# Windowed attention with routed experts and an MLP on one core: one step per tile of all eight heads in place of two half-steps of four

## The diff under test

- One step handles a tile with all eight heads. Hardware loops in attention are gone: all 18 tiles and the steps behind them are written out.
- Scores: even and odd heads (array rows 0 to 63 and 64 to 127) are issued in turn and go to two PSUM banks, for both halves of the queries.
- Row sums: the value tiles get a 65th column of ones for each head; ScalarE's exponentials no longer accumulate. Normalising reads the sums from PSUM and writes straight to `xall`; GpSimd's copy of it is gone.
- Logits: four products of 128 x 32 weights against the transposed tile, each to its own quarter of the columns, copied, transposed once, and summed by one reduction.
- Ranks: tile counts are accumulated in PSUM by further matmuls with `ones`.
- Both copies of the transposed probabilities are on ScalarE; the copy of the lower half of `vprev` goes from ScalarE to GpSimd.
- The weights of the first expert are loaded through SyncE's queue with steps 6 to 13, those of the second behind the loop.

```diff
-                        for j, p0 in heads(hp):
-                            for x in range(2):
-                                last = pe.matmul(b[x * W:(x + 1) * W, j * KH:(j + 1) * KH],
-                                                 qT[i][p0:p0 + D, j, x * W:(x + 1) * W],
-                                                 kT[i][p0:p0 + D, j, 0:3:2, :] if x else kT[i][p0:p0 + D, j, 0:2, :],
-                                                 start=True, stop=True)
+            def scores(T):
+                pe.wait_ge(s_qT, T + 1)
+                pe.wait_ge(s_kT, T + 1)
+                pe.wait_ge(s_klow, T + 1)
+                if T >= 1:
+                    pe.wait_ge(s_sm, HP * T)
+                for j in range(HP):
+                    for x in range(2):
+                        for p in range(2):
+                            rows = slice(p * D, (p + 1) * D)
+                            last = pe.matmul(bank[2 + p][x * W:(x + 1) * W, j * KH:(j + 1) * KH],
+                                             qT[T % 2][rows, j, x * W:(x + 1) * W],
+                                             kT[T % 3][rows, j, 0:3:2, :] if x else kT[T % 3][rows, j, 0:2, :],
+                                             start=True, stop=True)
+                last.then_inc(s_score, 1)
...
+            def ranks(G):
...
+                pe.matmul(rk[:, RK:RK + (GT + 1) * NE], before[:, :], oh[:, :, :].rearrange("p t e -> p (t e)"),
+                          start=True, stop=False, skip_group_check=True)
+                for t in range(GT):
+                    n = GT - t
+                    last = pe.matmul(rk[:, RK + (t + 1) * NE:RK + (GT + 1) * NE], ones[:, :],
+                                     oh[:, t:t + 1, :].to_broadcast([P, n, NE]),
+                                     start=False, stop=(t == GT - 1), skip_group_check=True)
...
+            def values(T):
...
+                        last = pe.matmul(av[x * W:(x + 1) * W, h // HP, at0:at0 + VW], prT[T % 2][:, h, x * W:(x + 1) * W],
+                                         (vnow if x else vprev)[:, T % 3, h, :], start=True, stop=True)
...
-                        for c in range(DC):
-                            last = pe.matmul(av[:, RL:RL + NE + 1], xsT[:, c, :], wg[:, c, :],
-                                             start=(c == 0), stop=(c == DC - 1))
+            def logits(T):
...
+                for c in range(DC):
+                    last = pe.matmul(bank[4][c * LW:(c + 1) * LW, 0:P], wg[:, c, :], xsT[T % 2][:, c, :],
+                                     start=True, stop=True)
...
+            transpose_qk(0)
+            for T in range(NT + 3):
+                if T < NT:
+                    scores(T)
+                if exists(T - 1, NT):
+                    values(T - 1)
+                if exists(T - 2, NT):
+                    logits(T - 2)
+                if T + 1 < NT:
+                    transpose_qk(T + 1)
+                if T < NT:
+                    transpose_pr(T, 0)
+                if T % GT == 2 and T >= 2 * GT - 1:
+                    ranks((T + 1) // GT - 2)
+                if exists(T - 2, NT):
+                    transpose_lg(T - 2)
+                if T < NT:
+                    transpose_pr(T, 1)
+                if exists(T - 1, NT):
+                    transpose_xs(T - 1)
...
@@ scalar @@
+            for T in range(NT + 3):
+                if T < NT:
+                    exponents(T, 0)
+                if exists(T - 2, NT):
+                    take_logits(T - 2)
+                if T < NT:
+                    exponents(T, 1)
+                    take_pr(T, 0)
+                if T + 1 < NT:
+                    take_q(T + 1)
+                if T < NT:
+                    take_pr(T, 1)
...
+                if exists(T - 1, NT):
+                    take_xs(T - 1)
...
@@ vector @@
+            for T in range(NT + 3):
+                if T < NT:
+                    take_scores(T)
+                if exists(T - 1, NT):
+                    normalise(T - 1)
+                if T + 1 < NT:
+                    take_k(T + 1)
+                if exists(T - 2, NT):
+                    take_logits(T - 2)
...
@@ sync @@
-            for T in range(1, NT + 4):
+            for T in range(1, NT + 3):
                 if T < NT:
                     load_v(T)
                 if T + 2 < NT:
                     load_qk(T + 2)
-                if T >= 4:
-                    store_x(T - 4)
+                if T >= 3:
+                    store_x(T - 3)
+                if 6 <= T < 6 + 2 * DC:
+                    weights_piece(sp, 0, T - 6)
+            for n in range(2 * DC):
+                weights_piece(sp, 1, n)
```

More of the change, by code:

```diff
@@ L88, in attention_moe_mlp_kernel @@
         kraw = [put("W", f"kraw{i}", [P, H, D]) for i in range(3)]
[L91 to L99, removed]
+        vnow = put("W", "vnow", [KH, 3, H, VW])
+        vprev = put("W", "vprev", [KH, 3, H, VW])
+        qT = [put("W", f"qT{i}", [P, HP, P]) for i in range(2)]
+        kT = [put("W", f"kT{i}", [P, HP, 3, W]) for i in range(3)]
+        sm = put("W", "sm", [P, H, KH])
+        pr = [put("W", f"pr{i}", [P, H, KH]) for i in range(2)]
+        prT = [put("W", f"prT{i}", [KH, H, P]) for i in range(2)]
+        xsT = [put("W", f"xsT{i}", [P, DC, P]) for i in range(2)]
         at["W"] = 0
@@ L129, in attention_moe_mlp_kernel @@
         masks = sb("masks", [P, 3, KH])
-        mask = [sb(f"mask{i}", [P, KH]) for i in range(3)]
         zrow = sb("zrow", [ET, 2, HW])
-        wg = sb("wg", [P, DC, NE + 1])
+        wg = sb("wg", [P, DC, LW])
         tie = sb("tie", [P, GT, NE])
@@ L137, in attention_moe_mlp_kernel @@
         one8 = sb("one8", [P, NE])
[L139 to L142, removed]
+        mx = [sb(f"mx{i}", [P, H]) for i in range(2)]
+        rse = sb("rse", [P, 2, H // 2])
+        rsr = sb("rsr", [P, 2, H // 2])
+        lgs = sb("lgs", [P, P])
         lg = sb("lg", [P, GT, NE + 1])
@@ L167, in attention_moe_mlp_kernel @@
         cnti = sb("cnti", [P, NE], i32)
-        bank = [ctx.enter_context(nc.psum_tensor(f"bank{i}", [P, 512], fp32)) for i in range(8)]
+        bank = [ctx.enter_context(nc.psum_tensor(f"bank{i}", [P, 512], fp32)) for i in range(6)]
+        av = ctx.enter_context(nc.psum_tensor("av", [P, 2, 512], fp32))
+        bank += [av[:, 0, :], av[:, 1, :]]
         x_rows = nc.dram_tensor("x_rows", [(NE - 1) * R + TMAX * ET + ET, XW], fp32).ap()
@@ L177, in attention_moe_mlp_kernel @@
         s_wg = sem("s_wg")
+        s_wg0 = sem("s_wg0")
+        s_masks = sem("s_masks")
+        s_vone = sem("s_vone")
         s_load = [sem(f"s_load{i}") for i in range(3)]
@@ L253, in attention_moe_mlp_kernel @@
         VLOADS = 2 * 16
-        RL = HS * D
+        RK, LT = 264, 320
         LAG = 3
         block = ctx.enter_context(nc.Block())
-        def heads(hp):
-            return [(j, D * hp) for j in range(HS)]
         def exists(n, limit):
-            return not isinstance(n, int) or 0 <= n < limit
+            return 0 <= n < limit
         def fixed(eng):
@@ L272, in xt_bank @@
         def xt_bank(G, i):
-            return bank[4 + i] if isinstance(G, int) and G == 0 else bank[7]
+            return (bank[4 + i] if i < 2 else bank[6]) if isinstance(G, int) and G == 0 else bank[7]
         def load_w1(eng, e, signal):
@@ L330, in padding, with weights_piece, kind @@
                 eng.dma_start(x_rows[bass.ds(n + e * R, ET), :], zrow[:, :, :].rearrange("p h c -> p (h c)")).then_inc(signal, 16)
[L332 to L340, removed]
+        def weights_piece(eng, e, n):
+            w1, w2 = w1s[e % 3], w2s[e % 3]
+            c, fs = n, slice(2 * (n - DC), 2 * (n - DC) + 2)
+            if n < DC:
+                eng.dma_start(w1[:, c, :], moe_w1[e, c * P:(c + 1) * P, :]).then_inc(s_w[e], 16)
+            else:
+                eng.dma_start(w2[:, fs, :], moe_w2[e].rearrange("(c p) f -> p c f", p=P)[:, fs, :]).then_inc(s_w[e], 16)
+        def kind(T):
+            return 1 if T % TB == 0 else 2 if T % TB == TB // 2 else 0
         @block.sync
@@ L464, in _, with keys_before, values_before, scatter @@
             then(pool.memset(masks[0:W, 1, W:KH], NEG))
[L465 to L481, removed]
+            pool.memset(masks[W:P, 2, 0:W], NEG).then_inc(s_masks, 1)
+            pool.wait_ge(s_masks, 1)
+            pool.memset(vnow[:, :, :, D:VW], 1.0).then_inc(s_vone, 1)
+            pool.wait_ge(s_vone, 1)
+            pool.memset(vprev[:, 0, :, :], 0.0).then_inc(s_vup, 1)
+            pool.wait_ge(s_vup, 1)
+            pool.memset(wg[:, :, :], 0.0).then_inc(s_wg0, 1)
+            def keys_before(T):
+                pool.wait_ge(s_kT, T + 1)
+                pool.tensor_copy(kT[(T + 1) % 3][:, :, 1, :], kT[T % 3][:, :, 2, :]).then_inc(s_klow, 1)
+            def values_before(T):
+                pool.wait_ge(s_vload[T % 3], VLOADS * (T // 3 + 1))
+                pool.wait_ge(s_vup, T + 1)
```

(190 more changed lines are left out.)

238 lines of the change are left out of this document (36 added, 202 removed).

## The computation

```python
# q, k, v: [4, 8, 576, 64]; window of 64 positions
scores = scale * q @ k.T                       # per batch and head
mask = (rel >= 0) & (rel < 64)                 # rel = query position - key position
attn = exp(where(mask, scores, -1e9) - rowmax); attn /= attn.sum(-1) + 1e-9
x = (attn @ v) as [2304, 512]
# experts: tokens with x @ w_skip > 0 go to the expert of the largest logit of x @ w_gate
y = gate_w * (relu(x @ w1[e]) @ w2[e]);  x[chosen] += y
# MLP
h = x @ w_in                                   # 512 -> 2048
out = (h * clip(h + 3, 0, 6) / 6) @ w_out      # 2048 -> 512
```

## The kernel as it stood

| | value |
|---|---|
| time, median of 3 runs | 738.4 us (731.7 to 746.83) |
| the profiled execution's own time | 733.42 us |
| its span | 731.8 us |
| TensorE matmuls, busy | 682.9 us, 93% of the span |
| VectorE, busy | 276.9 us, 38% |
| ScalarE, busy | 255.1 us, 35% |
| GpSimd, busy | 83.8 us, 11% |
| last product with the values in the chain of waits | starts at 144.57 us |
| first gathered rows begin to load | 160.26 us |
| mean granted TensorE clock | 0.97 |

### Its profile

One profiled execution on the slowest core, in us unless ns is written; L12 is line 12 of the kernel. 1 busy time (PEld: TensorE's weight loads), 2 busy tenths in 40 slices (PEclk: granted clock), 3 DMA queues, 4 the chain that ended last, 5 costly groups with the idle time before them and its releaser, 6 DMA issues.

```text
span 731.8 us, 17226 instructions
## 1 busy us (share of the span) xinstructions
PE 682.9 (93%) x6512; PEld 598.5 (82%) x6512; DVE 276.9 (38%) x906; ACT 255.1 (35%) x695; POOL 83.8 (11%) x140
## 2 busy tenths in 40 slices
PE   5979999919889999969999999999999999999998
PEld 5868888807667877768989998999899899989986
DVE  2637888830111111146544223322432242234222
ACT  3747877601111111236543222322232232223221
POOL 4212234252112212100000000000000000000000
PEclk9969999958999999989999999999999999999999
DMA  6996667646776716435422000200200020001001
GB/s 147 252 230 165 151 168 215 212 128 240 270 261 235 256 63 204 134 122 171 117 86 87 1 1 0 86 0 0 79 7 0 0 86 0 0 0 44 2 1 43
DMA packets 94270, 78.05 MB, mean 107 GB/s; under 512 B 61889, under 2 KB 76997, under 8 KB 94224
## 3 DMA queue, kind: packets, MB, share of 16 engines
q1 hardware_dynamic: 81872, 39.26, 20.5%
q0 software_dynamic: 8784, 29.39, 11.3%
q10 hardware_dynamic: 3568, 8.79, 4.1%
HBM read 63.23 MB, written 17.52 MB: 110 GB/s over the span
## 4 chain that ended last, share of the span: by engine, by line
PE 82%; DMA 11%; DVE 2%; issue 2%; SPq 1%; ACT 0%; POOLq 0%; POOL 0%; DVEq 0%; ACTq 0%
PE bank L716 28%; PE bank L729 27%; DMA x_new<-yo,ytok 6%; PE bank L690 6%; PE bank L594 5%; PE bank L679 4%; PE bank L573 3%; PE bank L602 3%; PE bank L635 2%; DMA xin<-x_rows 2%; DMA kraw<-in_k 2%; PE bank L616 2%; PE bank L701 1%; PE bank L649 1%; SPq L355 1%
## 5 line engine op out<-in xcount | busy, mean ns | idle before, releaser
L859 ACT ACTIVATE rel<-bank,half 128x384 f32<-128x384 f32 x96 | 55.7, 580 | 185.8 <-PE bank L716 185.8
L1065 DVE SCALAR_TENSOR_TENSOR act<-rel,bank 128x384 f32<-128x384 f32 x96 | 53.1, 553 | 170.1 <-ACT rel L859 170.0
L729 PE MATMUL bank<-wo_hi,g_lo 128*128 128x512 f32 x288 | 113.8, 395 | 0.0
L729 PE MATMUL bank<-wo_lo,g_hi 128*128 128x512 f32 x288 | 113.5, 394 | 0.0
L729 PE MATMUL bank<-wo_hi,g_hi 128*128 128x512 f32 x288 | 113.4, 394 | 0.0
L716 PE MATMUL bank<-xT_hi,wi_hi 128*128 128x384 f32 x384 | 83.3, 338 | 0.7 <-ACT xT_hi L852 0.7
L716 PE MATMUL bank<-xT_hi,wi_lo 128*128 128x384 f32 x384 | 82.8, 337 | 0.0
L716 PE MATMUL bank<-xT_lo,wi_hi 128*128 128x384 f32 x384 | 82.0, 334 | 0.0
L1069 DVE TENSOR_TENSOR g_lo<-act,g_hi 128x384 fp32r<-128x384 f32 x96 | 53.6, 558 | 67.2 <-ACT g_hi L870 67.2
L716 PEld LDWEIGHTS bank<-xT_hi,wi_hi 128*128 128x128 f32 x384 | 68.9, 188 | 7.8 <-ACT xT_hi L852 1.1
L679 PEld LDWEIGHTS bank<-xeT,w1s 128*64 128x64 f32 x2176 | 68.0, 141 | 6.7 <-issue 4.4
(11 more groups left out here) (111 smaller groups left out, 738.2 us busy)
## 6 DMA issues: line engine op xcount, KB each, us to landing
w2s<-in_moe_w POOLq DMA_DIRECT2D x6, 2048.0 KB, 9.9
w1s<-in_moe_w POOLq DMA_DIRECT2D x6, 2048.0 KB, 14.7
qraw<-in_q SPq DMA_DIRECT2D x36, 128.0 KB, 3.3
kraw<-in_k SPq DMA_DIRECT2D x36, 128.0 KB, 3.4
vnow<-in_v SPq DMA_DIRECT2D x36, 128.0 KB, 3.4
x_new<-xall SPq DMA_DIRECT2D x18, 256.0 KB, 3.5
xn<-x_new SPq DMA_DIRECT2D x18, 256.0 KB, 3.5
out<-ot SPq DMA_DIRECT2D x18, 256.0 KB, 2.1
```

The lines of the kernel that those rows point to most:

```text
L729: last = pe.matmul(bank[4 + i][:, :], a[f % 4][:, i * P:(i + 1) * P], b[:, f, :], start=(f == 0 and n == 0), stop=(f == FC2 - 1 and n == 2))
L859: sc.activation(rel[f % 2][:, :], bank[f % 4][:, 0:GN], ACT.Relu, scale=1.0 / 6.0, bias=half[:, :]).then_inc(s_rel, 1)
L1065: dve.scalar_tensor_tensor(out=act[f % 2][:, :], in0=rel[f % 2][:, :], scalar=1.0, in1=bank[f % 4][:, 0:GN], op0=ALU.min, op1=ALU.mult).th ...
```

## Timing with the edit

Faster: a run takes 2.8% less time than it did.

The changed kernel takes 716.98 us (median of 10 runs, 712.94 to 721.43) against 739.44 us for the kernel before (median of 10, 731.7 to 746.83). The ratio is 0.9717, 95% interval 0.9673 to 0.9761: faster, by about 21 us. It compares the means, 716.6 and 737.4 us, and leaves out the slow run of 746.83 us.

What follows compares the result with a forecast made beforehand. TensorE was taken to set attention's pace: net 0.9 us over some 17 tiles gives 15 us, later weights 7, the second expert's weights cost near 2. Minus 20, with 2 to spare: 738.4 to about 716 us, range 701 to 730.

Steps and rivals of the forecast that it cites:

- Scores at quarter array: Attention scores per tile: interleaving the row halves too takes 32 products from 2 x 1.02 us to 1.2 us, saving 0.8 us.
- Logits: Logits per attention tile, with their transpose: 0.80 us should fall to 0.4 us.
- the first two terms: TensorE's work per attention tile: scores save 0.8 us, logits fall from 0.80 to 0.4 us.
- One chain per tile gives time back: Attention step: one chain of scores, minima, exponentials, transposes, with less to fill it, gives back 0.3 us.
- Early stall: Attention, 40 to 60 us: loads starved behind the first expert's weights, 176 matmuls against 272, cost 7 us.
- moving those weights later returns most: First expert's weight loads in attention: issuing them later returns most of the 7 us lost to starved loads, say 7.
- The second expert's 4 MB behind attention: After attention: these weights stand in SyncE's queue ahead of the first gathered rows, a cost near 2 us.
- The last 2 of the forecast's 22 us: Whole kernel: the sum was minus 20 us, "with 2 to spare", taking 738.4 to about 716 us.
- The forecast slower way: Attention: single chain leaves TensorE gaps, clock falls to 0.66, 5.7 us becomes 8.6, about 765 us; chance of slower 0.07.

## Looking back

### Why the forecast came out right, and where it was off

The forecast was 716 us, the time is 716.98 us. The main cause of the gain is that TensorE has less work per tile of attention. It set the pace before, busy for 19.96 of 20 us and without a wait in the chain, so a tile's 6.90 us were all its work. Two hand-offs to the other engines per tile cost it nothing then, so having one of them less can't be what was gained. In the changed kernel that work is 5.4 us and the tile takes 5.67. With the weight loads moved late in the old kernel, attention ends at 134.9 us; with all weights kept out of attention in the new one, at 114.0 us. That is 21.0 us apart, about what 17 steps at 1.23 us give (20.9).

- **Scores at quarter array: right, bigger than said.** The forecast read from the old trace that the two column halves already overlap, and took 1.2 us for 32 products, the pace at which the values were issued. They take 1.03 to 1.08 us, half of the old 2 x 1.02. When the products were issued by row half again, the group grew by 0.47 us and the step by the same 0.47. The Trainium skill, page TensorEngine Tiling (Array Packing), section Key Properties, says that tiles of the array load weights and multiply independently; the trace agrees, 32 ns per product against 64 ns.
- **Logits: right in sign, smaller than said.** The forecast saved 0.4 us of 0.80. The new form takes 0.35 us and 0.30 us for its transpose, so 0.15 us are saved. With the old form put back alone the step grew by 0.43 us to 6.10, but there its products took 1.03 us and not the 0.80 of the kernel before, so 0.43 overstates the saving.
- **Work without a term in the forecast.** The values fell from 2 x 0.61 to about 1.09 us, and with the full-array transposes this makes up most of the 0.35 us that the first two terms leave. The forecast came to 5.7 us of work, where the traces show 5.4. The new row sums, ranks and copies weren't put back one by one, so which of them frees this time isn't shown.
- **One chain per tile gives time back: right in size, not in path.** The forecast took 0.3 us, for a chain through scores, minima, exponentials and transposes, and said that VectorE shouldn't bind. TensorE waits about 0.28 us in a step, but for VectorE: scores, minima and normalising come before the logits' transpose, and in the steps where this wait is seen the exponentials aren't in the chain. With the wait, the net saving per tile was forecast at 0.9 us and measured at 1.23: 15 us in all instead of 21.0. The mis-sized term is TensorE's work.
- **Early stall: right, 7 us forecast, 10.3 measured.** The old kernel with only its weight loads moved behind half-step 30 ended attention at 134.9 us instead of 145.2. The forecast counted the missing matmuls between 40 and 60 us alone; the stall began at about 35 us, with TensorE busy for 2.00 of the 5 us up to 40.
- **The step that failed: "moving those weights later returns most", taken as 7 us net.** The forecast asked what the new place would free and not what it would fill. At 5.7 us a step the loads, stores and scatters alone keep the DMA share at 0.75 to 0.86; with 512 KB of weights more per step it is about 1.0, and TensorE lost time between 80 and 100 us waiting for keys and values. Taking the weights out of attention ended it at 114.0 us instead of 119.6: 5.6 us lost. Loading them through another queue changed nothing (119.6 us), so it is what the DMA engines have to move, not the order in the queue.
- **The second expert's 4 MB behind attention: right in sign, 2 us forecast, 4.5 measured, and the reason given was mostly wrong.** The forecast blamed their place ahead of the gathered rows in SyncE's queue. Loaded through ScalarE's queue they still left 18.2 us between the last product and the first gathered rows, against 19.6 in the changed kernel and 15.1 before. What grows is the time that transfers take to land: the last scatter took 6.28 us in that run and 2.29 before, and the DMA share of the stretch is 0.84 in the changed kernel and 0.38 before. No run kept all weights out of this stretch, so how much of the 4.5 us is theirs is argued and not shown.

So the move of the weights netted nothing by the time of the first gathered rows (10.3 won, 5.6 and 4.5 lost) where the forecast had 5 us for it, and the shortfall on the step and the overcount on the weights cancelled in the sum: 21 us by then, 20 forecast. The last 2 of the forecast's 22 us had no term at all. That the number was hit to 1 us is in part luck.

What stays open: the traces add up to 14.1 us and the medians differ by 22.5. The MLP's part of that, 2.0 us more, isn't of the change: the old kernel with late weights shows the same MLP time (419.4 us against 419.7). The expert stage, which the forecast left as it was, looks longer with the new attention: 158.8 us in the changed kernel and 155.7 to about 160.5 in its four variants that keep the first expert's weights in attention, against 153.9 and 154.7 in the two traces of the old form. Why is open. The kernel before varies by 15 us from run to run, and only one of its executions was traced, one of its shortest. Its longer executions have a lower mean granted clock (0.958 at 736.99 us, 0.974 at 731.48 us); in which stage they lose the time isn't shown. The forecast slower way, a low clock through gaps in the single chain, didn't come: the granted clock stayed at 1.00 from 20 to 120 us.

The Trainium skill, page DMA: Bandwidth & Descriptors, section Why small descriptors are slow (HBM only), gives small packets a fixed cost each. The rows here agree in direction: at a share of about 1.0 the engines moved 232 to 251 GB/s in attention, where q, k and v come in pieces of 256 bytes, and 401 GB/s at 1.02 (180 to 185 us of the kernel before) when the weights of the experts were loading. How much of the difference is that cost, no run shows.

### What to carry to other kernels

Where an engine is packed without a gap, sum the distances between starts, not the mean durations, and take work out of that engine; a step then loses what this engine loses, less the wait that the next chain sets. Before a transfer is moved to a quieter place, add its share to the DMA share of that place at the new, faster pace: a step that gets shorter by a fifth makes the same loads denser by about a fifth. A share near 1.0 alone isn't the sign of a loss (at 6.14 us a step TensorE was busy for 19.52 of 20 us beside a share of 1.06); look for loads in the chain of waits. And a forecast is checked term by term, since two wrong terms can add up to the right time.

### What the runs showed that had not been expected

- Score products on 64 x 64 of the array issued by row half, first all of one half and then all of the other, still overlap where the halves meet: up to 14 of them shared a stretch of 0.15 us where one row half shows 8, and 32 took 1.55 us instead of 2.04. Here the order alone didn't undo the overlap.
- Four logits calls appear as eight instructions in either form. With the 128-column tile as weights and 9 moving columns they take 1.03 us (0.80 in the kernel before), with 32 columns of weights, four column quarters and 128 moving columns 0.35 us. Their weight loads last 192 ns each against 108 ns; that these loads set the time of the first form is a likely reading, but no run separates them from the overlap of the four quarters.
- Slower steps cost less than their sum where loads are part of the limit: 0.47 us more per step, 18 times, moved the end of attention by 2.7 us and not by 8.5.
